# Attention followed by two mixture layers: the first group's x is split during the last attention unit, and the last low half of w_in at its end

**Profile.** How to read it: one execution, slowest core, us unless ns; L and a number is a source line. 1 busy time by engine, 2 the same in 40 slices (tenths; PEclk the granted TensorE clock), 3 DMA queues, 4 the chain that set the end, 5 groups by cost and what they waited for, 6 DMA issues and landing times.

```text
span 996.7 us, 19791 instructions
## 1 busy us (share of the span) xinstructions
PE 972.5 (98%) x5432; PEld 845.1 (85%) x5433; DVE 546.7 (55%) x1322; ACT 441.8 (44%) x1088; POOL 482.9 (48%) x564
## 2 busy tenths in 40 slices
PE   7999899999999999999999999999999999999994
PEld 6899799998999999999998888888888888888883
DVE  4677522224225234233245887686777777767762
ACT  5899743334243333342243444354444444444431
POOL 5666578766786787687736222112221221122121
PEclk9999999999999999999999999999999999999998
DMA  7999567969999999998712975887876858584211
GB/s 179 216 222 222 113 227 253 303 206 336 312 310 328 313 326 302 309 297 288 235 53 95 288 227 168 266 275 245 260 223 203 256 178 269 158 279 143 57 51 51
DMA packets 252495, 225.25 MB, mean 226 GB/s; under 512 B 84620, under 2 KB 182412, under 8 KB 252432
## 3 DMA queue, kind: packets, MB, share of 16 engines
q1 hardware_dynamic: 214352, 185.02, 61.6%
q0 software_dynamic: 9280, 28.62, 8.0%
q10 hardware_dynamic: 28800, 10.83, 4.7%
HBM read 140.68 MB, written 85.82 MB: 227 GB/s over the span
## 4 chain that ended last, share of the span: by engine, by line
PE 93%; DVE 2%; issue 2%; ACT 1%; POOL 1%; DMA 0%; SPq 0%; POOLq 0%; ACTq 0%
PE bank L1618 21%; PE bank L1626 21%; PE bank L1524 20%; PE bank L1541 20%; PE bank L1456 3%; PE bank L1440 2%; PE bank L1478 2%; PE bank L1464 1%; PE bank L1566 1%; PE bank L1558 1%; DVE hT L1231 1%; PE bank L1453 1%; DMA q_raw<-q 0%; DVE he L1245 0%; SPq L463 0%
## 5 line engine op out<-in xcount | busy, mean ns | idle before, releaser
L1626 PE MATMUL bank<-W,he 128*128 (+1 forms) x960 | 224.8, 390 | 2.5 <-DVE he L1245 2.5
L1618 PE MATMUL bank<-W,xe 128*128 (+1 forms) x960 | 224.5, 389 | 0.0
L1541 PE MATMUL bank<-W,gs 128*128 128x512 f32 x864 | 215.4, 394 | 0.0
L1626 PEld LDWEIGHTS bank<-W,he 128*128 128x128 f32 x960 | 179.8, 188 | 40.8 <-issue 3.7
L1618 PEld LDWEIGHTS bank<-W,xe 128*128 128x128 f32 x960 | 180.1, 188 | 37.4
L1524 PE MATMUL bank<-xs,W 128*128 128x384 f32 x768 | 199.0, 340 | 1.9 <-DVE xT_low L1122 1.7
L1541 PEld LDWEIGHTS bank<-W,gs 128*128 128x128 f32 x864 | 160.4, 188 | 29.3
L1231 DVE STREAM_TRANSPOSE hT<-bank 32x256 f32<-32x256 f32 x320 | 144.0, 450 | 36.2 <-PE bank L1618 25.3
L781 POOL DMA_INDIRECT out<-y_sb,yrow x40 | 41.2, 1030 | 227.6 <-DVE y_sb L1253 218.1
L940 ACT ACTIVATE hq<-bank 32x256 f32<-32x256 f32 x320 | 119.6, 374 | 61.1 <-PE bank L1618 43.5
L1524 PEld LDWEIGHTS bank<-xs,W 128*128 128x128 f32 x768 | 139.1, 188 | 8.3 <-issue 1.8
(11 more groups left out here) (181 smaller groups left out, 1024.5 us busy)
## 6 DMA issues: line engine op xcount, KB each, us to landing
W<-split_weights SPq DMA_DIRECT2D x112, 512.0 KB
raw<-moe_w SPq DMA_DIRECT2D x128, 256.0 KB
split_weights<-raw SPq DMA_DIRECT2D x112, 256.0 KB
split_weights<-xT SPq DMA_DIRECT2D x99, 256.0 KB, 4.0
xg<-x_by_expert ACTq DMA_DIRECT2D x160, 64.0 KB
v_pairs<-v SPq DMA_DIRECT2D x16, 544.0 KB, 4.2
q_raw<-q SPq DMA_DIRECT2D x16, 288.0 KB, 3.6
out<-zeros SPq DMA_DIRECT2D x12, 384.0 KB
```

The lines of the kernel that those rows point to most:

```text
L1541: ins = nc.tensor.matmul(y_ps[t][:], gs[c % 2][:, gl, t * P:(t + 1) * P], w_out_s[:, wl, c], start=(c == 0 and gl + wl == 0), stop=(c == F ...
L1618: ins = nc.tensor.matmul(h2_ps[par][:, f * 512:(f + 1) * 512], xe[par][:, xl, d * P:(d + 1) * P], weights(e, wl, d * FE + f * 512), start= ...
L1626: ins = nc.tensor.matmul(ye_ps[par][:], he[par][:, hl, c * P:(c + 1) * P], weights(e, wl, W1COLS + c * DM), start=(c == 0 and wl + hl == 0 ...
```

**Old kernel.**

| what | value |
|---|---|
| median of 3 runs | 999.48 us (998.96 to 999.87) |
| the profiled execution's own time | 998.4 us |
| its span | 996.7 us |
| granted TensorE clock, mean, as a share of full speed | 0.997 |
| busy: TensorE matmuls / VectorE / ScalarE / GpSimd | 98% / 55% / 44% / 48% |
| chain that ended last, by engine | TensorE 93%, VectorE 2%, issue 2%, ScalarE 1%, GpSimd 1%, DMA 0% |
| all waits of TensorE (matmuls) for others, whole span | 13.0 us in 12 waits |
| of these, where attention ends and the dense layer begins | 1.7 us for the low half of x, 0.7 us for normalized probabilities, 0.5 us for copies into xT |

**Reference program.**

```python
def reference(q, k, v, w_in, w_out, w_gate, w_noise, noise, w1, w2):
    # q, k, v: (4, 8, 576, 64)
    scores = q @ k.transpose(0, 1, 3, 2) / 8.0
    rel = pos[:, None] - pos[None, :]
    scores = where((rel >= 0) & (rel < 64), scores, -1e9)
    attn = exp(scores - max); attn /= attn.sum(-1) + 1e-9
    x = (attn @ v).transpose(0, 2, 1, 3).reshape(2304, 512)
    h = x @ w_in                                # w_in (512, 2048)
    x = (h * sigmoid(1.702 * h)) @ w_out        # w_out (2048, 512)
    logits = x @ w_gate + log1p(exp(x @ w_noise)) * noise      # 8 experts
    # top two experts per token, softmax of their logits as weights wt
    out = sum over the two of wt * (relu(x @ w1[e]) @ w2[e])   # w1 (8, 512, 1024)
    return out
```

**Modification.** The split of the first group's x is interleaved with the last copies of attention on ScalarE and VectorE: ScalarE makes two of the four high pieces after its copy of the third-last group's probabilities and two after the last copy; VectorE puts one low piece after each of the last four copies into xT. The low half of the last chunk of w_in moves, on GpSimd, from between the last two normalizations to behind the setting of the routing constants. The load of w_out's first chunk is issued one unit sooner, that of the second before the wait for that low half. TensorE's waits for the last low half and for the last copies into xT move from the start of the dense layer to the last chunk of the up product and the first down product.

```diff
@@ SyncE @@
+            sp.wait_ge(attended, (UNITS - 1) * GROUPS)
+            load_out(0)
+            sp.wait_ge(attended, UNITS * GROUPS)
+            load_out(1)
             sp.wait_ge(raw_low, UNITS)
-            sp.wait_ge(attended, UNITS * GROUPS)
-            for c in range(2):
-                load_out(c)
             sp.dma_start(noise_sb[:], noise.rearrange("(t p) e -> p t e", p=P)).then_inc(noise_loaded, 16)
@@ GpSimd @@
-            def body(i):
+            def body(i, last):
                 for m in range(6):
                     norm(i * 6 + m, m)
                     if m % 3 == 0:
                         high_of_w(i, m // 3)
-                    if m % 3 == 1:
+                    if m % 3 == 1 and not (last and m == 4):
                         low_of_w(i, m // 3)
-            body(0)
-            with pool.Fori(1, LOOP) as i:
-                body(i)
+            body(0, False)
+            with pool.Fori(1, LOOP - 1) as i:
+                body(i, False)
+            body(LOOP - 1, True)
...
             pool.wait_ge(routing_consts, 7)
+
+            low_of_w(LOOP - 1, 1)
@@ ScalarE @@
-            last = UNITS * GROUPS
-            for j in range(3, 0, -1):
-                copy_pT(last - j, (last - j) % 6)
-
             def split_x(g, parts):
 
                 for c in parts:
                     if c == 0 and g == 0:
-                        act.wait_ge(o_copied, UNITS * GROUPS)
+                        act.wait_ge(o_copied, PAIRS * GROUPS)
+                        act.wait_ge(scored, (UNITS - 1) * GROUPS)
 
                     after(act, hidden, (g - 1) * FC)
                     nc.scalar.activation(x_high(g, c), xT[:, c, g * TG:(g + 1) * TG], ACT.Copy).then_inc(xs_high, 1)
+
+            last = UNITS * GROUPS
+            copy_pT(last - 3, 3)
+            split_x(0, range(0, 2))
+            copy_pT(last - 2, 4)
+            copy_pT(last - 1, 5)
+            split_x(0, range(2, DC))
...
-                if g == 0:
-                    split_x(g, range(DC))
@@ VectorE @@
-            last = UNITS * GROUPS
-            invert(last - 1, (last - 1) % 6)
-            for j in range(5, 0, -1):
-                copy_o(last - j, (last - j) // 6, (last - j) % 6)
-
             def split_x(g, parts):
...
+            last = UNITS * GROUPS
+            invert(last - 1, (last - 1) % 6)
+            copy_o(last - 5, LOOP - 1, 1)
+            for c in range(DC):
+                copy_o(last - 4 + c, LOOP - 1, 2 + c)
+                split_x(0, range(c, c + 1))
...
-                if g == 0:
-                    split_x(g, range(DC))
@@ TensorE @@
                 after(pe, g_low, n - 1)
+                if n == FC - 1:
+                    pe.wait_ge(raw_low, UNITS)
...
                 pe.wait_ge(g_low, n + 1)
+                if n == 0:
+                    pe.wait_ge(o_copied, UNITS * GROUPS)
...
-            pe.wait_ge(raw_low, UNITS)
-            pe.wait_ge(o_copied, UNITS * GROUPS)
+            pe.wait_ge(raw_low, UNITS - 1)
             for g in range(NG):
                 mlp(g, g == 0)
```

**After the run.** The kernel needs nearly the same time, 0.27% less.

| | before | after |
|---|---|---|
| median | 999.92 us (998.02 to 1001.96, 13 runs) | 997.83 us (995.60 to 998.64, 13 runs) |
| ratio, 95% interval | | 0.9973 (0.9963 to 0.9982) |
| the profiled execution's own time | 998.4 us | 998.3 us |
| its span | 996.7 us | 996.6 us |
| second-last transpose of probabilities to first up product | 5.40 us | 2.94 us |

The kernel is 2.7 us faster by the ratio (1.8 to 3.7 us), yet the two profiled spans differ by 0.1 us. So the profiles have to be compared at the place of the change, from a common point. TensorE's work up to its second-last transpose of probabilities (112.79 before, 113.37 after) is the same in both, so the last two rows of the table count from there.

What follows compares the result with a forecast made beforehand. Behind attention TensorE was taken to lead the chain with 93% of the span. Savings of 0.7 and 1.65 us, about 2.35, came off 999.48 us to give 997.1 us, 8 times in 10 between 996.3 and 998.6.

Steps and rivals of the forecast that it cites:

- 0.7 + 1.65: Where attention ends: TensorE's waits before the last transpose of probabilities (about 0.7 us) and first up product (nearly all 1.70) go.
- TensorE leads from there and nothing is tied to absolute time: Behind attention's end: dense and expert stages start and end sooner by the same amount, about 2.35 us.
- Two high pieces just fit on ScalarE: Before the second-last copy of probabilities: two 0.44 us pieces, copy done about 114.5, transpose ends near 114.6, costing TensorE nothing.
- The earlier loads release nothing that TensorE waits for: Loads of w_out at the dense layer's start: they only keep w_out ahead of the earlier start; no gain counted.
- the sum: Where attention ends: the savings at TensorE's two holes added together, about 2.35 us off the kernel.

**Why the prediction was right, and where it was not.**

The prediction was 997.1 us (996.3 to 998.6), 2.35 us less than before; the kernel took 997.83 us, 2.1 us less by the medians and 2.7 us less by the ratio (1.8 to 3.7).

- **Main cause.** Two holes of TensorE where attention ends are closed: 0.70 us before the last transpose of probabilities, in which GpSimd was busy with a low half of w_in, and 1.70 us before the first up product (the first chunk of x @ w_in), in which x was copied and split. In the traces the first up product follows the second-last transpose of probabilities after 2.94 us in place of 5.40, that is 2.46 us sooner, and the third is 2.42 us sooner. The prediction said 0.7 + 1.65 = 2.35.
- **The gain reaches the end.** The prediction held that TensorE leads from there and nothing is tied to absolute time. In two traces in which the granted clock never fell on the way, it is 883.9 us from the second-last transpose to the end in the kernel before, and 881.6 us in the change with one load of w_out issued 2 us later, which took the change's own time: 2.3 us less. And with 6.65 us of extra wait put in front of the first up product of the kernel before, the run took 7.6 us more (6.1 to 9.0): nothing is absorbed behind.
- **Two high pieces just fit on ScalarE.** The prediction had them and the copy of probabilities behind them done as the transpose ends, so that TensorE doesn't wait. That is so, with 0.37 us to spare before ScalarE's last copy; with four pieces there in place of two, the attention products wait 0.54 us and the first up product comes 0.34 us later.
- **The step that failed: "The earlier loads release nothing that TensorE waits for".** With the rest of the change in place but both loads of w_out behind the wait for the last low half of w_in, as before, TensorE waits 2.78 us before its third up product, the granted clock goes to half for about 3 us of the products behind it, and the kernel takes 1002.08 us, 0.22% (0.11 to 0.32) more than the kernel before. Moving the low half of w_in later had made the old order of the loads costly: they would be issued at 119.12, and ScalarE takes the first at about 119.1. The forecast came out right in spite of this, because the change moved the loads too and the sum had no term for them. That the first is asked for a unit sooner is worth nothing: without that, 997.63 us.
- **What the prediction left out: the parts depend on each other.** It added the holes as if they were separate. The low half of w_in moved alone closes its hole and gives nothing (1001.55 us, ratio 1.0013, 1.0003 to 1.0023), because it then runs at the same time as VectorE's low pieces of x, which take 3.05 us in place of 1.97, and TensorE waits 0.70 us for the second piece. Held back until these are done, it takes nothing from them (1.96 us) and that wait is gone. The split moved alone brings the first up product 1.44 us sooner and not 1.70, because the normalization beside it takes 1.14 us in place of 0.83. With both moved, the low half of w_in starts only when VectorE's last piece is done (0.24 us behind it), the normalization starts before the first piece and keeps its 0.83 us, and the whole 2.46 us are there. That the moved half misses VectorE's pieces was no part of the prediction: in this the sum had luck.
- **The two profiled spans.** They differ by 0.1 us, since the execution profiled after had lost 0.58 us in attention and lost 1.6 us more near 551, where the granted clock fell to half for about 3 us. A second trace of the kernel before shows the same loss at another place, behind the hole of 1.70 us.
- **What stays open.** In two of four traces with that hole the clock fell behind it, so closing it may also save 1.7 us in some executions. The measured 2.7 us (1.8 to 3.7) leaves room for some of that beside the 2.4 us, but doesn't show it, and filling the hole of the kernel before with throwaway products gave 0.9994 (0.9985 to 1.0003). What makes the clock fall near 551 in 6 of 14 traces wasn't settled; taking small products apart there went with a clock that held, in one trace, and cost about as much in waits for routing. Where the low half moved alone loses 0.8 us more behind the third up product isn't known either. No version was clearly faster than the change.

**What to carry to other kernels.**

When a piece of work moves off the critical path, look at what its old end released: here two loads stood behind it, and without moving them as well the gain of 2.4 us turned into a loss of about 2 us. Then look at what else runs in its new place, because GpSimd and VectorE slowed each other by as much as the hole that was closed. A gain of 2 us among executions that differ by 4 is read in the trace from a common instruction to the next stage's first, and from there to the end between traces in which the clock holds, not from two spans.

**What the runs showed of the hardware.**

- VectorE's subtraction of two SBUF tiles and GpSimd's at the same time: four VectorE pieces took 3.05 us against 1.97 alone, GpSimd's 1.52 against 1.27; apart in time they took 1.96 and 1.28 again. Of the four it was one that took longer, 1.63 us against 0.55, and it ended 0.4 us behind GpSimd's instruction, as if the two took turns. Beside VectorE's pieces GpSimd's normalization took 1.14 us against 0.83 where a piece had begun before it; where it had begun before the piece it kept its 0.83, and the piece took 0.90 against about 0.55.
- The granted clock fell to half behind a wait of TensorE as short as 1.70 us in two traces of four. In the one trace with a wait of 2.78 us and the one with 8.35 us it was at half when TensorE began again. Near 551 it fell in 6 of 14 traces with TensorE busy throughout, behind about 4.4 us of transposes and products of 16 columns among large ones. Each time matmuls ran at half for about 3 us and lost 1.5 to 1.8 us.
